# Gated attention and two expert stages: expert blocks of two tiles taken through w1 as 256 moving columns

**Trace summary.** How to read it: one execution, slowest core, us unless ns; L and a number is a source line. 1 busy time by engine, 2 the same in 40 slices (tenths; PEclk the granted TensorE clock), 3 DMA queues, 4 the chain that set the end, 5 groups by cost and what they waited for, 6 DMA issues and landing times. The chain is left out here.

```text
span 1062.0 us, 18333 instructions
## 1 busy us (share of the span) xinstructions
PE 993.4 (94%) x6758; PEld 838.5 (79%) x6758; DVE 518.1 (49%) x1577; ACT 341.8 (32%) x678; POOL 254.0 (24%) x270
## 2 busy tenths in 40 slices
PE   1688989898999799999999999999999999999995
PEld 0588879797999778788788788788787878888784
DVE  6999989888553376556556556554000000000000
ACT  5777868674643121211212212111111111111110
POOL 6767584737020111001001010011010101010010
PEclk9899889899999999999999999999999999999998
DMA  6223131312111694755567555765675556765550
GB/s 209 76 90 105 39 129 56 129 39 76 60 58 57 233 296 157 275 214 200 183 240 269 178 190 194 268 225 199 217 264 203 205 193 242 277 218 212 210 192 8
DMA packets 43736, 182.88 MB, mean 172 GB/s; under 512 B 7018, under 2 KB 26773, under 8 KB 33280
## 3 DMA queue, kind: packets, MB, share of 16 engines
q1 hardware_dynamic: 38144, 167.49, 45.6%
q0 software_dynamic: 5504, 14.22, 3.5%
HBM read 163.49 MB, written 20.92 MB: 174 GB/s over the span
## 5 line engine op out<-in xcount | busy, mean ns | idle before, releaser
L2509 PEld LDWEIGHTS cum<-e_xT,e_w_sb 128*128 128x128 f32 x2976 | 339.6, 192 | 8.8 <-issue 0.9
L2509 PE MATMUL cum<-e_xT,e_w_sb 128*128 128x128 f32 x2976 | 344.9, 276 | 0.7 <-ACT e_xT L2363 0.7
L2526 PE MATMUL sc<-e_w_sb,e_hT 128*128 128x384 f32 x992 | 330.2, 486 | 0.0
L2526 PEld LDWEIGHTS sc<-e_w_sb,e_hT 128*128 128x128 f32 x992 | 183.6, 190 | 115.0
L2367 ACT ACTIVATE e_hT<-cum 128x512 f32<-128x512 f32 x124 | 74.0, 597 | 427.3 <-PE cum L2509 427.3
L2462 DVE SCALAR_TENSOR_TENSOR e_xs_sb<-sc,e_xs_sb 128x384 f32<-128x384 f32 x31 | 19.2, 618 | 296.4 <-PE sc L2526 296.4
L2405 DVE CUSTOM_DVE_ANT_0 e_product<-e_xs_sb,e_gwb 128x384 f32<-128x384 f32 x279 | 135.8, 552 | 0.0
L2469 POOL DMA_INDIRECT rows_dram<-e_xs_sb,e_slot x31 | 33.3, 1076 | 318.1 <-DVE e_slot L2439 307.5
L2475 POOL DMA_INDIRECT out_x<-e_xs_sb,e_token x31 | 30.5, 982 | 295.0 <-DVE e_token L2460 285.2
L1771 PE MATMUL yp<-state_in,qkT 96*128 96x96 f32 x384 | 76.4, 282 | 4.8 <-DVE prob L1312 4.7
L1773 PE MATMUL yp<-v_in,prob 128*128 128x96 f32 x384 | 77.3, 284 | 0.0
(11 more groups left out here) (265 smaller groups left out, 1119.3 us busy)
## 6 DMA issues: line engine op xcount, KB each, us to landing
e_w_sb<-in_moe_w SPq DMA_DIRECT2D x80, 1536.0 KB, 6.9
e_xs_sb<-rows_dram SPq DMA_DIRECT2D x62, 193.0 KB, 5.7
a_in<-in_a SPq DMA_DIRECT2D x24, 384.0 KB, 4.6
v_in<-in_v SPq DMA_DIRECT2D x24, 192.0 KB, 2.5
q_in<-in_q SPq DMA_DIRECT2D x24, 192.0 KB, 2.4
k_in<-in_k SPq DMA_DIRECT2D x24, 192.0 KB, 2.6
rows_dram<-filler SPq DMA_DIRECT2D x20, 193.0 KB, 2.9
e_gwb<-in_moe_gates SPq DMA_DIRECT2D x1, 1728.0 KB, 9.4
```

Of the source, the lines that this page charges most:

```text
L2509: last = nc.tensor.matmul(hp[f // HB][:, (f % HB) * P:(f % HB + 1) * P], w1_sb[:, k % 2, c, f * P:(f + 1) * P], xT[:, g % 2, c, :], start= ...
L2526: last = nc.tensor.matmul(yp[g % 2], hT[:, f, :], w2_sb[:, k % 2, f, :], start=(f == 0), stop=(f == KF - 1))
```

**Old kernel.**

- median of 3 runs: 1064.2 us (1064.11 to 1064.77)
- profiled execution: time: 1063.69 us
- profiled execution: span: 1062.0 us
- granted TensorE clock, mean: 0.974
- PE / PEld busy: 993.4 us / 838.5 us
- DVE / ACT / POOL busy: 518.1 / 341.8 / 254.0 us
- PE matmul through w1, L2509: 344.9 us busy, x2976
- PE matmul through w2, L2526: 330.2 us busy, x992
- weight loads from memory: x80, 1536 KB each, 6.9 us to landing
- row loads: x62, 193 KB each, 5.7 us to landing

**Task.**

```python
# attention, per batch and head, over t: S = a_t * S + k_t v_t^T (complex), y_t = q_t . Re(S)
def _moe_ref(x, modality_id, w_gate, modality_bias, w1, w2):      # N, D, E, F = 3072, 384, 8, 1024
    logits = x @ w_gate + modality_bias[modality_id]
    e_idx = np.argmax(logits, axis=1)
    gate_w = softmax(logits)[np.arange(N), e_idx]
    for e in range(E):
        mask = e_idx == e
        h = np.maximum(x[mask] @ w1[e], 0.0)
        out[mask] = gate_w[mask, None] * (h @ w2[e])
    return out

def _moe2_ref(x, w_skip, w_gate, w1, w2):
    do_compute = x @ w_skip > 0
    out = x.copy()
    # the rows of do_compute: out = x + gate * expert(x), as above, without a bias
    return out
```

**Modification.** Both tiles of a pair go through w1 as one matmul of 256 moving columns, in four fills of a PSUM bank rather than two per tile; both are transposed ahead of it. Ranks are made once per block, with the counts of both tiles side by side (`onehot` and `before` get a place for each tile of a block), after the next block's first w2 result. Row loads are issued by block, two blocks ahead. `product` has four buffers, not three. The attention's `q_t` and `prob` are allocated so that the stage's small tiles take their place. The program's block has no GpSimd drain at its end.

```diff
@@ -312,10 +313,8 @@
     shrink = sb("shrink", [P, B, GW])
     qw = sb("qw", [P, H, D])
     kw = sb("kw", [P, H, D])
-    q_t = sb("q_t", [P, 2, H, 2, D])
     k_t = sb("k_t", [P, 3, H, 2, D])
     qkT = sb("qkT", [D2, 2, 2, H, P])
-    prob = sb("prob", [P, 2, H, P])
     state = sb("state", [D2, B * H, D])
     state_in = sb("state_in", [D2, B, H + 1, D])
     fac_log = sb("fac_log", [D2, B * H])
@@ -336,6 +335,8 @@
     slot_f = sb("slot_f", [P, B])
     slot = sb("slot", [P, 2, B], I32)
     xT = sb("xT", [P, KT, P])
+    q_t = late.enter_context(nc.sbuf_tensor("q_t", [P, 2, H, 2, D], F32))
+    prob = late.enter_context(nc.sbuf_tensor("prob", [P, 2, H, P], F32))
 
     tri_mid = tmp("tri_mid", [P, P])
     tri_turn = tmp("tri_turn", [P, P])
@@ -2213,13 +2215,9 @@
     def sem(n):
         return ctx.enter_context(nc.semaphore(f"e_{n}"))
 
-    w1_sb = sb("w1_sb", [P, 2, KD, F])
-    w2_sb = sb("w2_sb", [P, 2, KF, DM])
-    xs_sb = sb("xs_sb", [P, R, WIDTH])
-    xT = sb("xT", [P, 2, KD, P])
-    hT = sb("hT", [P, KF, P])
-    gwb = sb("gwb", [P, E + 1, DM])
-    product = sb("product", [P, HOT, DM])
+    xT = sb("xT", [P, 2, KD, 2 * P])
+    hT = sb("hT", [P, KF, 2 * P])
+    product = sb("product", [P, HOT + 1, DM])
     lg = sb("lg", [P, E + 1])
     valid = sb("valid", [P, 1])
     lost = sb("lost", [P, R])
@@ -2228,15 +2226,19 @@
@@ -2228,15 +2226,19 @@
     expsum = sb("expsum", [P, 1])
     pick = sb("pick", [P, E])
     first = sb("first", [P, 1])
-    onehot = sb("onehot", [P, HOT, E])
-    before = sb("before", [P, HOT, E])
+    onehot = sb("onehot", [P, HOT, 2, E])
+    before = sb("before", [P, HOT, 2, E])
     ranks = sb("ranks", [P, E])
     slot_f = sb("slot_f", [P, 1])
     slot = sb("slot", [P, R], I32)
     token = sb("token", [P, R], I32)
+    w1_sb = sb("w1_sb", [P, 2, KD, F])
+    w2_sb = sb("w2_sb", [P, 2, KF, DM])
+    xs_sb = sb("xs_sb", [P, R, WIDTH])
+    gwb = sb("gwb", [P, E + 1, DM])
     xp, hp = banks.tp, banks.cum
     yp = [b[:, 0:DM] for b in banks.sc]
-    rank_ps, routed_ps = banks.up[:, 0:E], banks.up[:, E:2 * E]
+    rank_ps, routed_ps = banks.up[:, 0:2 * E], banks.up[:, 2 * E:3 * E]
@@ -2277,16 +2287,15 @@
             sp.dma_start(w2_sb[:, k % 2], weights[k // BLOCKS][1][bass.ds(e, 1)].rearrange("o p g d -> p (o g) d")
                          ).then_inc(w2_loaded[k % 2], 16)
 
-        def load_x(g):
-            k, second = block_of(g)
-            table = tables[stage(g)].row[kind_of(k % BLOCKS) > 0]
+        def load_x(k):
+            table = tables[k // BLOCKS].row[kind_of(k % BLOCKS) > 0]
             col = column_of(k % BLOCKS)
             row = sp.value_load(table[0:1, col:col + 1], min_val=0, max_val=rows.shape[0] - 2 * P)
-            if second:
-                row = row + P
-            if g >= R:
-                sp.wait_ge(row_sent[g % R], 16 * (g // R))
-            sp.dma_start(xs_sb[:, g % R, :], (rows, rows2)[stage(g)][bass.ds(row, P), :]).then_inc(xs_loaded[g % R], 16)
+            for t, g in enumerate(tiles(k)):
+                if g >= R:
+                    sp.wait_ge(row_sent[g % R], 16 * (g // R))
+                sp.dma_start(xs_sb[:, g % R, :], (rows, rows2)[stage(g)][bass.ds(row + t * P if t else row, P), :]
+                             ).then_inc(xs_loaded[g % R], 16)
 
...
+        def next_x(k):
+            if k == EARLY:
                 att.rows_sent(sp, att.chunks)
                 sp.wait_ge(filled[0], 16 * E)
                 sp.wait_ge(tables[0].late_ready, 1)
-            if g == TILES:
+            if k == BLOCKS:
                 rows2_sent(KNOWN)
                 sp.wait_ge(tables[1].early_ready, 1)
-            if g == TILES + 2 * EARLY:
+            if k == BLOCKS + EARLY:
                 rows2_sent(TILES)
                 sp.wait_ge(filled[1], 16 * E)
                 sp.wait_ge(tables[1].late_ready, 1)
-            load_x(g)
...
+            load_x(k)
+            if k == BLOCKS + EARLY - 1:
                 fill_tails(1)
 
         def free_slot(k):
 
             n = k + 2
-            if n == 2 * BLOCKS or n == 2 * BLOCKS + 1:
-                return
             if n % BLOCKS == 0:
                 sp.wait_ge(tables[n // BLOCKS].early_ready, 1)
             if n % BLOCKS == EARLY:
                 sp.wait_ge(tables[n // BLOCKS].late_ready, 1)
             e = expert_of(n)
-            sp.wait_ge(h_full, 2 * (last_of(k) + 1))
+            sp.wait_ge(h_full, fills(k + 1))
             load_w1(n, e)
-            if 2 * EARLY <= last_of(k) + 3 < ALL:
-                next_x(last_of(k) + 3)
-            sp.wait_ge(y_full, last_of(k) + 1)
+            if n >= EARLY:
+                next_x(n)
+            sp.wait_ge(y_full, tiles(k)[-1] + 1)
             load_w2(n, e)
 
@@ -2339,50 +2346,57 @@
         load_w1(0, e0)
         att.rows_sent(sp, att.chunks - 1)
         load_x(0)
-        load_x(1)
         load_w2(0, e0)
         e1 = expert_of(1)
         load_w1(1, e1)
         load_w2(1, e1)
-        for g in range(2, 2 * EARLY):
-            load_x(g)
+        load_x(1)
+        load_x(2)
         fill_tails(0)
-        for k in range(2 * BLOCKS):
-            for t in tiles_of(k % BLOCKS)[:-1]:
-                g = k // BLOCKS * TILES + t
-                if g + 3 >= 2 * EARLY and g + 3 < ALL:
-                    sp.wait_ge(h_full, 2 * (g + 1))
-                    next_x(g + 3)
+        for k in range(LAST - 2):
             free_slot(k)
-            if k + 2 >= 2 * BLOCKS and last_of(k) + 3 < ALL:
-                next_x(last_of(k) + 3)
...
     def act_program(act):
         def xT_out(g):
+            k, t = place_of(g)
             act.wait_ge(xT_full, g + 1)
-            nc.scalar.copy(xT[:, g % 2], xp[g % 2][:, 0:DM].rearrange("p (c t) -> p c t", t=P)).then_inc(xT_ready, 1)
-
-        def relu(g, half):
-            act.wait_ge(h_full, 2 * g + half + 1)
-            nc.scalar.activation(hT[:, HB * half:HB * (half + 1), :], hp[half][:, :].rearrange("p (f t) -> p f t", t=P),
+            nc.scalar.copy(xT[:, k % 2, :, t * P:(t + 1) * P], xp[g % 2][:, 0:DM].rearrange("p (c t) -> p c t", t=P)
+                           ).then_inc(xT_ready, 1)
+
+        def relu(k, i):
+            n = len(tiles(k))
+            w = 4 // n
+            act.wait_ge(h_full, fills(k) + i + 1)
+            nc.scalar.activation(hT[:, w * i:w * (i + 1), 0:n * P], hp[i % 2][:, :].rearrange("p (f t) -> p f t", t=n * P),
                                  ACT.Relu).then_inc(h_ready, 1)
 
         def gate_sum(g):
             act.wait_ge(less_ready, g + 1)
             nc.scalar.activation(less[:], less[:], ACT.Exp, accum_out=expsum[:]).then_inc(exp_ready, 1)
 
...
-        xT_out(0)
-        for g in range(ALL):
-            relu(g, 0)
-            relu(g, 1)
-            if g + 1 < ALL:
-                xT_out(g + 1)
-            if 1 <= g <= TILES:
-                gate_sum(g - 1)
-            if stage(g) == 0:
-                act.wait_ge(y_full, g + 1)
-                nc.scalar.activation(xs_sb[:, g % R, 0:DM], yp[g % 2], ACT.Copy,
-                                     scale=xs_sb[:, g % R, GATE:GATE + 1]).then_inc(y_kept, 1)
+        for g in tiles(0):
+            xT_out(g)
+        for k in range(LAST):
+            n = len(tiles(k))
+            routed = tiles(k - 1) if 1 <= k <= BLOCKS else []
+            for g in routed[:-1]:
+                gate_sum(g)
+            for i in range(2 * n):
+                relu(k, i)
+                if n == 2 and i == 2:
+                    for g in routed[-1:]:
+                        gate_sum(g)
+            if k + 1 < LAST:
+                for g in tiles(k + 1):
+                    xT_out(g)
+            if n == 1:
+                for g in routed[-1:]:
+                    gate_sum(g)
+            for g in tiles(k):
+                if stage(g) == 0:
+                    act.wait_ge(y_full, g + 1)
+                    nc.scalar.activation(xs_sb[:, g % R, 0:DM], yp[g % 2], ACT.Copy,
+                                         scale=xs_sb[:, g % R, GATE:GATE + 1]).then_inc(y_kept, 1)
@@ -2397,12 +2411,15 @@
 
         def route(g):
             s = g % R
+            k, t = place_of(g)
+            hot, here = onehot[:, k % HOT, t, :], before[:, k % HOT, t, :]
+            after = before[:, k % HOT, 1, :] if t + 1 < len(tiles(k)) else before[:, (k + 1) % HOT, 0, :]
             dve.wait_ge(y_kept, g + 1)
             stepped(nc.vector.tensor_scalar(valid[:], xs_sb[:, s, TOKEN:TOKEN + 1], float(N), None, ALU.is_lt))
             for e in range(E + 1):
-                if e >= HOT:
-                    dve.wait_ge(step, steps[0] - HOT + 1)
-                stepped(nc.vector.tensor_tensor_reduce(out=product[:, e % HOT], in0=xs_sb[:, s, 0:DM], in1=gwb[:, e, :], scale=1.0,
+                if e > HOT:
+                    dve.wait_ge(step, steps[0] - HOT)
+                stepped(nc.vector.tensor_tensor_reduce(out=product[:, e % (HOT + 1)], in0=xs_sb[:, s, 0:DM], in1=gwb[:, e, :], scale=1.0,
```

(173 more changed lines are left out.)

**Effect.** Change in run time: -1.6%.

| | before | after |
|---|---|---|
| median of 4 runs | 1064.15 us (1061.77 to 1064.77) | 1045.93 us (1045.57 to 1048.03) |
| profiled execution: time | 1063.69 us | 1045.57 us |
| profiled execution: span | 1062.0 us | 1043.9 us |
| granted TensorE clock, mean | 0.974 | 0.974 |

The ratio is 0.9837, with a 95% interval of 0.9817 to 0.9857: 18.2 us faster. The prediction said 1052.5 us, in 1044 to 1059.

The account below looks back on a forecast made before the run. The prediction took TensorE to bound the expert stages. Its terms, -9.5 (w1), -4.0 (ranks), -3 (drain) and +5.3 (start), summed to -11.2 us, so 1052.5 us, range 1044 to 1059.

Parts of the forecast that it names:

- The bound: Expert stages: TensorE sets the time, each tile following the last without a gap, at full clock.
- The gain of the wider matmul: Pairs' w1: 1056 records of 256 columns replace 2112 of 128, 218 against 227 ns, 9.5 us less.
- The ranks: Rank matmuls in the expert stages: made 20 times, not 31, at 0.36 us each, 4.0 us less.
- The drain: Program's end: without the queue drain about 3 us less, anything from 0 to 6.
- The start: Start of the expert stages: 5.3 us more, from both first tiles' preparation and waiting for tiles 2 and 3.
- The first part: Before the first w1 matmul: both first tiles must be loaded and transposed, about 1.3 us more.
- The 4 us wait: Transposes of tiles 2 and 3, at about 376: loads land at about 380, some 4 us of waiting.
- The rival: Pair's second tile routed too late for ranks: overrunning 1.5 us at 11 pairs gives about 1069 us; slower 0.04.

Follow-up runs that it names:

- the kernel with the busy start: The kernel after, with 17 f32 matmuls on constants put into TensorE's waits ahead of the first expert block: 1043.71 us, ratio 0.979.

**Why the prediction was right in direction and range, and wrong in four of its terms.**

**The main cause.** The kernel became 18.2 us faster (1064.15 to 1045.93 us; the profiled spans differ by 18.1 us) mainly for two reasons. First, TensorE is the bound of both expert stages, without an idle gap, and has 12.4 us less to do there between the third tile's w1 and the last result (652.27 us instead of 664.65). Of these, 7.5 us are the w1 matmuls of pairs at 256 columns (with them split to 128 again, and all else kept, the same stretch took 659.78 us), and 4.5 us are ten of the 11 sets of rank matmuls that are gone (with 11 sets put back it took 657.18 us, 4.9 more); the rest, 0.3 us, is one tile's transposes that moved ahead of the stretch. Second, 7.1 us are the GpSimd drain at the program's end: the kernel before with the drain alone left out ended 2.48 us after its last store was issued, not 9.64 us. In the profiled runs the attention also ended 3.1 us earlier, and the dearer start of the expert stages took 4.5 us back.

**The bound was right.** The prediction took TensorE's own time as the limit of the stages. Splitting the wide matmuls lengthened the stretch from the third tile's w1 to the last result by 7.51 us, and adding 11 sets of rank matmuls by 4.91 us, so TensorE has no slack that could hide them. What left TensorE's work there alone kept the stretch to the hundredth: 664.65 us with and without the drain, 652.27 us with and without matmuls added ahead of the first pair.

**The gain of the wider matmul was sized 2 us too high.** The prediction set 227 ns for two records of 128 columns against 218 ns for one of 256, 9.5 us in all. It read 113 ns from a tile that began directly behind a set of ranks, where the first w1 matmuls take about 0.09 us longer (5.44 us against 5.35). Without ranks in front a record takes 111.5 ns, and one of 256 columns takes 10.36 us / 48 = 215.8 ns, less than the straight line gave. The difference of 7.2 ns, 1056 times, is 7.6 us. The section "Back-to-back issue gap" of the page "TensorE: Matmul & The Clock Gate" in the Trainium skill gives N / 2.4 + 2.5 ns for an isolated matmul of N columns. As an estimate from that page, with a record counted as two passes over its columns, 2 x 256 / 2.4 + 2.5 = 215.8 and 2 x 384 / 2.4 + 2.5 = 322.5 ns agree with the traces, while for 128 columns it would be 109.2, and the trace shows 111.5. The same section says that its formula leaves the weight loads out at small N, and that is the side on which 128 columns lie; no run here isolates whether they are what makes the difference. It also says that the formula comes out too high at large N in a stream, which the rows for 256 and 384 columns do not show.

**The ranks were sized 0.9 us too low**, the other face of the same slip: the prediction took 0.36 us for each set of rank matmuls, 4.0 us for 11. It was read between the first rank matmul and the next matmul's start, and the 0.09 us behind it was booked on w1. Eleven sets put back cost 4.91 us, 0.45 each.

**The drain was sized 4 us too low.** The prediction named the 8.7 us behind the last store and gave the drain 3 of them, with a range of 0 to 6, without a row that priced it. It is 7.1 us. This is the largest miss, and with the attention's share below it is why 1052.5 us was too slow.

**The start cost about what was forecast (5.3 us against 4.5), but for another reason.** Forecast were 1.3 us for a second tile before the first w1, and 4 us of waiting for tiles 2 and 3. The first part came to 2.6 us: from the first row load's issue to the first w1 was 3.66 us before and 6.28 us after, and 1.42 us of that was a wait for the second tile's rows. The 4 us wait never came. The loads of tiles 2 and 3 had landed at 373.7 and 374.3 us, 17.5 us after the first row load's issue for the later one, where the prediction had taken about 20; TensorE, on the other side, asked only at 376.66, as the first pair's w1 took 13.16 us. In place of the wait stands the clock: 0.66 granted between 360 and 370, where its two levels are 1.2 and 2.4 GHz, after TensorE had idled 4.3 us in three waits. At full clock the first pair and what follows to the third tile take 22.03 us, as measured with matmuls added ahead of them, against 24.59 us, so the low clock cost 2.6 us. Without it TensorE would have asked at about 374.1 us, an estimate (376.66 - 2.56), and waited at most some 0.2 us, so the forecast wait would have been too long even then. The rest of the start is a gain of 0.7 us: the first pair's own w1 is 0.34 us shorter, and the first set of ranks, 0.37 us before, now comes behind the third tile's w1. Together, 2.6 + 2.6 - 0.7 = 4.5 us. That the total lay near the forecast was luck.

The page "TensorE: Matmul & The Clock Gate" of the Trainium skill, under "What's actually happening", says that the gate has these two states only and turns idle TensorE to the lower one. The rows agree on the levels, with stretches of 3 us at 0.50 and at 1.00. On idle time they agree in part: the clock fell here after waits, but it also stayed at 0.50 in stretches in which TensorE was busy throughout, as from 351 to 360 us in the profile without the drain.

The wide matmul is not what slowed the first pair: split to 128 columns it took 12.62 us there too (364.06 to 376.68), where a later pair took 10.71.

**Three microseconds were in no term of the forecast.** The first row load was issued 3.07 us earlier in the profile after, and the attention's last matmuls came 3.2 us earlier. Its instructions are the same, and in the three other profiles with the same attention and the same placement of its buffers the load was issued at 358.27, 354.66 and 350.76 us, against 356.80 here and 359.87 and 359.22 with the old placement. The spread between equal programs is larger than the 3 us, and goes with the granted clock between 60 and 180 us (0.91 and 0.94 in the profile after, 0.97 and 1.00 in the earliest). Where the clock was alike, the moved buffers show no gain. The kernel before and the kernel after with w1 split to 128 columns had the same granted clock in each 60 us up to 240 (0.91, 0.89, 0.91, 0.94), and the same attention matmul starts within 0.12 us in them (the first two lines), but 3.2 us earlier in the kernel after (the third):

```profile
242.88 0.53 PE L1730 MATMUL cum<-half_sums,spread 96*96 96x32 f32 x4 [1.89 <-DVE half_sums L1254]
243.00 0.53 PE L1731 MATMUL cum<-half_sums,spread 96*96 96x32 f32 x4 [1.89 <-DVE half_sums L1255]
239.66 0.53 PE L1731 MATMUL cum<-half_sums,spread 96*96 96x32 f32 x4 [1.89 <-DVE half_sums L1255]
```

So the placement gave nothing of its own there. Yet all four profiles with the new placement issue this load before both with the old one, and the medians keep such a gain: with w1 split the kernel was 10.2 us faster than the kernel before, with 11 sets of ranks put back 14.5 us, which with the 7.5 and 4.9 us that these cost gives 17.7 and 19.4. Whether the change shifts the places where the clock falls stays open.

**The rival was far from coming true.** The strongest way to a slower time was that a pair's second tile would be routed too late for its ranks. In a pair of the first expert stage VectorE had the second tile's one-hot 12.75 us after the first w2 result ended (524.54 to 537.29), where 13.5 were forecast, and TensorE asked 16.78 us after that result: 4.0 us of slack, and no wait for ranks in the trace.

What stays open is what brings the clock down, and so the change's own share in the low clock at the start. All three profiles of the new order with nothing added at the start show it in the first pair, where TensorE was left to wait, but the kernel before with only the drain left out also had the clock at 0.50 there. It fell at 350.8, after a 2.80 us wait of TensorE for VectorE in the attention, and came back at 371.2. That wait stands in all six profiles; in four of them the clock fell about 1 us after it had ended, in two it stayed at full rate. The profile with only the drain left out, over a stretch in the attention and from 360 to 371:

```profile
351.00:354.00 3.00, 3.00 (x17) 3.00 (x16) 1.25 (x2) 0.00 (x0) 0.18 (x1) 0.50 0.87 199
360.00:371.00 11.00, 9.65 (x44) 8.87 (x44) 2.13 (x13) 1.55 (x4) 0.00 (x0) 0.50 0.93 352
```

**What to carry to other kernels.**

In a stage where TensorE never idles, price a change by start-to-start times of whole groups, and look at what stands in front of a group: a small matmul also slows what follows it, and read from one place only, its cost lands on the wrong line. Joining two f32 records of 128 columns into one of 256 saved 7 ns in 223, 3%, or 7.5 us in 21 pairs; eleven sets of tiny matmuls cost 4.9 us. Compare stretches that start behind the scatter: the attention's end moved by 9 us between profiles, and the stretch behind it repeated to the hundredth. Look at the time behind the last store as well: 7.1 us lay there, nearly as much as the wider w1 was worth.

**What the hardware showed that was not expected.**

- The GpSimd drain at the program's end took 7.1 us, although the last transfer had been waited for already.
- A set of four rank records of 8 or 16 columns costs 0.45 us, as each such record takes 0.11 us: no less than one of 128 columns.
- The low TensorE clock at the attention's end sits at another place from profile to profile: 351 to 354 and 351 to 371 us with the old order; 348 to 351 and 361 to 368, 361 to 368, 357 to 364, and 343 to 360 us with the new. It moves the time of equal code by some microseconds.
- The clock can stay at half rate while TensorE is busy: for 20 us in the kernel before without the drain (350.8 to 371.2), of which 351 to 360 without an idle moment, and for 17 us in the kernel with the busy start.
